# Dealing out the pieces of a down product among the attention steps: 24 after the first step, 3 or 4 after each later one

**Trace summary.** How to read it: one execution, slowest core, us unless ns; L and a number is a source line. 1 busy time by engine, 2 the same in 40 slices (tenths; PEclk the granted TensorE clock), 3 DMA queues, 4 the chain that set the end, 5 groups by cost and what they waited for, 6 DMA issues and landing times.

```text
span 558.8 us, 10566 instructions
## 1 busy us (share of the span) xinstructions
PE 508.1 (91%) x4432; PEld 474.5 (85%) x4432; DVE 274.0 (49%) x487; ACT 249.7 (45%) x638; POOL 160.6 (29%) x155
## 2 busy tenths in 40 slices
PE   5779569999779999499999999899999999999997
PEld 3579558899668999398999898897999799989997
DVE  3869944627926539636459715363304330432020
ACT  4828553517745338635268517325311531153111
POOL 3654632202422204322114214134203420342030
PEclk9989869999979999889999999899999999999999
DMA  8880000260001430002540100000100010001002
GB/s 271 268 330 2 0 1 21 77 245 2 0 1 48 156 139 1 0 2 78 190 143 1 38 1 1 1 1 1 65 22 1 0 65 22 0 1 73 14 0 86
DMA packets 15586, 33.09 MB, mean 59 GB/s; under 512 B 1330, under 2 KB 4402, under 8 KB 14772
## 3 DMA queue, kind: packets, MB, share of 16 engines
q1 hardware_dynamic: 13284, 28.22, 14.7%
q10 hardware_dynamic: 2256, 4.21, 2.2%
HBM read 27.71 MB, written 4.72 MB: 58 GB/s over the span
## 4 chain that ended last, share of the span: by engine, by line
PE 64%; DVE 22%; ACT 8%; DMA 2%; issue 2%; POOL 1%; SPq 0%; ACTq 0%; DVEq 0%
PE dense L354 43%; PE dense L539 11%; DVE tmp L817 10%; DVE tmp L828 5%; PE x_ps L401 3%; DVE qk L900 3%; PE pt_ps L388 3%; ACT vp L594 2%; PE score L375 2%; DMA x2keep<-w_in 2%; PE score L369 1%; DVE negmax L768 1%; POOL vrstd L1035 1%; ACT tmp L626 1%; DVE wr L823 1%
## 5 line engine op out<-in xcount | busy, mean ns | idle before, releaser
L354 PE MATMUL dense<-ar,wr 128*128 128x288 f32 x1152 | 170.4, 305 | 11.1 <-POOL ar L1000 7.0
L354 PEld LDWEIGHTS dense<-ar,wr 128*128 128x128 f32 x1152 | 161.0, 195 | 14.7 <-issue 8.3
L354 PE MATMUL dense<-xr,wr 128*128 128x288 f32 x1152 | 158.1, 298 | 2.6 <-ACT tmp L723 2.1
L354 PEld LDWEIGHTS dense<-xr,wr 128*128 128x128 f32 x1152 | 155.8, 191 | 3.6 <-ACT tmp L723 2.4
L817 DVE SCALAR_TENSOR_TENSOR tmp<-tmp,taps 128x576 f32<-128x576 f32 x64 | 68.6, 1072 | 23.7 <-ACT tmp L626 22.5
L1000 POOL TENSOR_TENSOR ar<-tmp,ar 128x576 fp32r<-128x576 f32 x32 | 42.9, 1346 | 107.0 <-ACT ar L637 107.0
L988 POOL TENSOR_TENSOR vp<-vp,recip 128x512 f32<-128x512 f32 x36 | 37.5, 1042 | 92.3 <-DVE recip L793 92.3
L594 ACT ACTIVATE vp<-score,bias 128x128 f32<-128x128 f32 x128 | 45.3, 366 | 35.5 <-DVE bias L772 34.9
L539 PE MATMUL dense<-wr,ar 128*128 128x288 f32 x448 | 60.2, 295 | 0.0
L539 PEld LDWEIGHTS dense<-wr,ar 128*128 128x128 f32 x448 | 59.7, 188 | 0.0
L1048 POOL TENSOR_TENSOR ar<-vp,ar 128x576 fp32r<-128x576 f32 x16 | 24.6, 1539 | 119.6 <-ACT ar L733 119.6
(11 more groups left out here) (76 smaller groups left out, 516.0 us busy)
## 6 DMA issues: line engine op xcount, KB each, us to landing
vp<-v_rows SPq DMA_DIRECT2D x36, 256.0 KB, 3.0
out_t<-vp SPq DMA_DIRECT2D x16, 288.0 KB, 2.1
qk<-k_t SPq DMA_DIRECT2D x3, 1152.0 KB, 5.4
qk<-q_t SPq DMA_DIRECT2D x3, 1152.0 KB, 7.8
x2keep<-w_in ACTq DMA_DIRECT2D x2, 1024.0 KB, 7.4
qk<-w_in SPq DMA_DIRECT2D x1, 2048.0 KB, 9.2
x2keep<-w_out ACTq DMA_DIRECT2D x1, 1280.0 KB, 7.4
vp<-w_spatial_t SPq DMA_DIRECT2D x1, 1152.0 KB
```

Of the source, the lines that this page charges most:

```text
L354: last = mm(dst, stationary(a, t), moving(c, t), start=(t == 0 and n == 0), stop=(t == (of or len(tiles)) - 1 and n == 2))
```

**Starting point.**

| | us |
|---|---|
| median of three runs | 560.69 (559.03 to 561.02) |
| the profiled execution | 560.64 |
| its span, first to last instruction | 558.8 |
| TensorE busy with matmuls | 508.1 (91%) |
| VectorE busy | 274.0 (49%) |
| ScalarE busy | 249.7 (45%) |
| GpSimd busy | 160.6 (29%) |

**Reference program.**

```
scores = q @ k^T / 8, masked to 0 <= i - j < 64;  x = softmax(scores) @ v     # x: 576 x 512
h = relu(x @ w_in)                                # up product, 512 -> 1024
gate = sigmoid(conv3(h));  x2 = (h * gate) @ w_out  # down product, 1024 -> 512
x2 -> second block -> out
```

**Patch.** One table of numbers is replaced. The sum stays 64, the order of the pieces among themselves stays, and so does the order of the attention work. With it move the points at which VectorE's program copies the finished tiles: the copy of d = 0 from step 4 to step 1, of d = 1 from step 5 to step 2, of d = 2 from step 8 to step 6; that of d = 3 stays at step 11.

```
-        SHARES = [5, 10, 5, 5, 4, 4, 5, 5, 5, 6, 5, 5]
+        SHARES = [24, 4, 4, 4, 4, 4, 4, 4, 3, 3, 3, 3]
```

**Outcome.** Change in run time: -3.8%.

The changed kernel takes 538.37 us, the median of 4 runs (537.78 to 539.36), against 560.85 before; the ratio is 0.962 (95% interval 0.960 to 0.965). The forecast was 538.9. The span of the profiled execution went from 558.8 to 536.0 us.

A forecast was written before the change was run, and what follows sets the result against it. TensorE, 91% busy, was taken as the bound, with 19.9 us of waits for exponentials in three mixed stretches, each followed by half clock. 560.64 - 22.0 gain + 0.3 friction = 538.9 us, range 536.6 to 542.5.

The forecast's parts named there:

- The hole is the place, and its filling is nearly exact: Before window 1's scores: 19 more pieces fill TensorE's wait of about 7.2 us in stretches 2 and 3, window 1 starting unchanged.
- a sign of being wrong: Half clock in steps 1 to 3, steps 4 to 7 over 3.5 us, or window 1 waiting over 0.3 us for pieces.
- 22.0: Summed gain in us of the three mixed stretches: 6.1, 8.1 and 7.8.
- The first stretch: Pieces start at 69.29 at half clock; they bound window 1, at 80.7 us; the stretch gains 6.1 us.
- Steps 1 to 3 are bound by the loop: From scores to next scores, 3.37 us each; TensorE idles 0.83, 0.42 and 0.42 us.
- Steps 4 to 12: Steps 4 to 7 take 3.46 us each, steps 8 to 12 3.10, 2.40, 2.42 and 2.65; 34.5 us from window 1's scores.
- VectorE's copies cost nothing: Three finished-tile copies (L835) come earlier, no more of them; up to 0.1 us a stretch, counted as friction.
- Nothing is given back: After each stretch: only the new idle time takes the hole's place on the path, and the up product shifts whole.
- friction: Allowance of 0.1 us a stretch, 0.3 in the sum, covering the earlier VectorE copies.
- Rivals 2, 3 and 4: Mostly half clock, 568.7 us (chance 0.02); loop longer than 3.37, 548.2 (0.04); hole only moves, no change, 560.6 (0.02).
- Rival 1: TensorE's clock falls in the new gaps of steps 1 to 3, 2.5 us a stretch: 546.4 us; chance 0.03.
- one mechanism with two prices: Each wait costs twice: its idle time (7.20 us in stretch 2), then half clock (5.0 us giving back 2.5).

The follow-up runs named there:

- experiment 1: Kernel before with 24 pieces in step 0 and 1, 0, 0 in steps 1 to 3, later steps as before: 559.58 us, ratio 1.001.
- experiment 3: Kernel before with shares 24, 2, 2, 2, 4, 4, 4, 4, 5, 5, 4, 4: 545.92 us, ratio 0.977.
- experiment 4: Kernel before with the changed kernel's later steps, but the 19 pieces put behind window 1's scores (shares 5, 23, 4, ...): 560.63 us, ratio 1.003.
- experiment 5: Kernel before, its shares kept, with 50 useless matmuls between step 0's pieces and window 1's scores: 552.13 us, ratio 0.988.
- experiment 6: Kernel before with shares 14, 14, 4, 4, 4, 4, 4, 4, 3, 3, 3, 3, filling half of the hole: 547.18 us, ratio 0.979.
- experiment 7: Kernel before with shares 24, 6, 5, 5, 4, 4, 4, 4, 2, 2, 2, 2: 532.96 us, ratio 0.954; again 533.17.
- experiment 2: Kernel before with shares 24, 1, 0, 0, 4, 4, 5, 5, 5, 6, 5, 5 and 14 useless matmuls in each of steps 1 to 3: 551.33 us, ratio 0.986.
- experiment 8: Kernel before with shares 24, 6, 5, 5, 4, 4, 4, 4, 2, 2, 2, 2 and 46 useless matmuls ahead of the first stretch's pieces: 531.67 us, ratio 0.951.

**Why the prediction was right, point by point.**

- **The hole is the place, and its filling is nearly exact.** Right. The step that was mis-sized is the price of a matmul in a long row. 0.128 us came from the difference of two short rows; 72 took 9.71 us, and the 57 more than in the row of 15 cost (9.78 - 2.21)/57 = 0.133 each. So window 1 waits for pieces and not for exponentials in the second and third stretch: it starts 9.71 us after the first piece where it had been 9.42. These 0.29 us lie just under the 0.3 that was named as a sign of being wrong. That, twice, is nearly the whole difference between 22.0 and 21.3.
- **The first stretch.** Window 1 at 11.60 us after the first piece, predicted 11.4 (80.7 less 69.29): the same cause.
- **Steps 1 to 3 are bound by the loop.** Right in place and size: 3.36, 3.36 and 3.37 us in the second stretch, with 0.84, 0.45 and 0.46 idle (forecast 3.37, and 0.83, 0.42, 0.42). Step 1, which no row had shown, has the loop's length.
- **Steps 4 to 12.** From window 1's scores to the up product it is 34.41, 34.60 and 34.40 us in the three stretches, predicted 34.5. Within them step 4 of the second stretch took 3.64 us (160.29 to 163.93), over the 3.5 that was named as a sign of being wrong. The change didn't make it so: the same step took 3.64 before (171.24 to 174.88). The 3.46 came from the first stretch's rows, where nothing of the kind happens.
- **VectorE's copies cost nothing.** The steps with copies (1, 2 and 6) are no longer than their neighbours; right, though no run moved the copies alone.
- **Nothing is given back.** The up products and all that follows lasted as before, within 0.1 us.
- **The number is nearer than the working.** 538.9 against 538.37 is in part luck. The stretches gave 0.7 us less than the 22.0 of the sum, or 0.4 after friction; the medians lie 22.5 apart, so some 1.2 us come from parts of the program that the change doesn't touch. On the 21.3 us alone the time would have been about 539.5, well inside the range.
- **Rivals 2, 3 and 4** are out by the same rows. The granted clock is 1.00 from 80 to 114 us, from 140 to 185 and from 211 to 256; steps 1 to 3 take 3.36 or 3.37 us and not 3.87; and no wait of the scores in a stretch is longer than 0.84.
- **Rival 1, the clock falls in the new gaps.** It didn't here, but the reason that I gave against it is weak. I had taken one stretch at 26 to 28 us as proof that the clock bears gaps. In the profile of the changed kernel the same instructions, with as little work in the same window, are where the clock falls, and just behind it they run at half clock (columns as above):

```profile
26.00:28.00 2.00, 0.82 (x11) 0.61 (x12) 1.93 (x6) 1.64 (x8) 1.61 (x2) 0.88 1.06 408
28.00:30.00 2.00, 1.81 (x19) 1.29 (x16) 1.52 (x4) 1.85 (x7) 1.69 (x3) 0.50 0.77 236
```

  And experiment 1 shows the rival at work: behind gaps of 2.04 us the clock fell, for 8.3 us by the medians. The Trainium skill (TensorE: Matmul & The Clock Gate, "A second HAM failure mode: psum-queue depth-cycling") tells of a clock that swings between half and full where TensorE idles briefly between groups of matmuls often enough. Experiment 1 agrees: 559.6 against 551.3 with the gaps filled. The changed kernel and experiment 3 idle between groups too, by up to 0.84 and 1.64 us, and kept the full clock. So the forecast held with the gaps that 4 pieces leave, and it would not have held with the 1, 0 and 0 pieces of experiment 1; the rival's chance of 0.03 rested on a row that couldn't carry it.
- **The forecast treated the change as one mechanism with two prices.** The runs show three parts, none of which is free of the others: step 0 alone gives nothing (experiment 1), the rest of the table alone gives nothing (experiment 4), and the clock alone gives 5.8 of the 21.3 us in the stretches (experiment 5).

**What to carry to other kernels.**

When independent work is dealt out into the gaps of a latency-bound chain, fill the longest gap first, then give every later step just what its loop hides, and take it from the steps where TensorE is the bound. Where TensorE is the bound a gap costs its length, and here up to 2.2 us more through the clock behind it (step 1 took 7.01 us behind the hole of 7.20 and 4.84 with the clock kept; behind a hole of 3.64 it was 1.5 us more); a share moved out of a step can open such a gap where there was none. Price a matmul by a row as long as the one that is to be made. And where a profile can show the changed part of the program alone, compare that part: here the rest moved the times by up to 3 us with no change in it.

**What was not expected of the hardware.**

- TensorE's clock can fall after a hole has ended, not only in it: it was full through 3.64 us of idling and at 0.53 in the two microseconds of dense work behind them (experiment 6, second stretch).
- The same instructions ahead of the mixed stretches ran at half clock at other places from one execution to the next: at 36 to 40 us before (0.52 and then 0.63; the prediction took only the first two), which is the start of the first up product, and at 28 to 34 after, with the start of the up product at full clock:

```profile
36.00:38.00 2.00, 2.00 (x28) 1.93 (x25) 1.97 (x4) 0.39 (x1) 0.50 (x1) 1.00 0.97 370
```

  The rows of that up product, before and then after:

```profile
36.78 22.16 PE L354 MATMUL dense<-xr,wr 128*128 128x288 f32 x156
36.41 20.94 PE L354 MATMUL dense<-xr,wr 128*128 128x288 f32 x156
```

  The first stretch then began 1.61 us earlier. 1.22 us of that are in these rows, and 0.29 in the product with v just ahead of them (0.98 us before, 0.69 after). The half clock at 28 to 34 us cost next to nothing, for the product with v behind it started at 35.79, against 35.87 before. Half clock costs time where TensorE is the bound.
- Behind the third stretch the same happens once more. TensorE waits there 2.1 us for ScalarE (L723) in every profile, and the 48 matmuls that follow took 8.1 or 8.2 us in five of the thirteen and 6.6 in eight; at the 8.17 below the granted clock was 0.50 in 332 to 334 us, at the 6.63 it stayed at 1.00. The changed kernel's profile, then experiment 7's:

```profile
330.78 8.17 PE L354 MATMUL dense<-xr,wr 128*128 128x288 f32 x48 [2.14 <-ACT tmp L723]
326.92 6.63 PE L354 MATMUL dense<-xr,wr 128*128 128x288 f32 x48 [2.13 <-ACT tmp L723]
```

  So one and the same gap costs 1.5 us or nothing from one profile to the next, and the lengths of gaps above (0.84 and 1.64 us held, 2.04 fell) are no limit; what decides wasn't tested.
- The kernel before lay between 556.2 and 561.3 us over all its runs; that spread is larger than the 3 us which separate some of these kernels. Runs side by side tell them apart only where their intervals don't meet, and the stretches' own length in the profile does it better.
- Useless matmuls made the mixed stretches shorter three times: by 5.8 us (experiment 5), 9.1 (experiment 2 against 1) and 2.0 to 2.1 (experiment 8 against 7). The medians fell by 7, by 8.3 and, with intervals that overlap, by 1.3 and 1.9.
